# Staging of the second expert's first weight layer, and the two heads' masked logits, in a fused linear-attention and routed-FFN kernel

### What does this kernel compute?

```
# gated linear attention, B=4, H=8, S=768, D=48
for t in range(S):
    state = alpha[:, :, t, :, None] * state + einsum('bhd,bhe->bhde', k[:, :, t], v[:, :, t])
    y[:, :, t] = einsum('bhd,bhde->bhe', q[:, :, t], state)
x = y.transpose(0, 2, 1, 3).reshape(3072, 384)

# 8 experts, one per row: D=384, F=1024
logits = normalised(x) @ normalised(expert_emb).T / tau
expert_idx = argmax(logits); gate_w = softmax(logits)[expert_idx]
for e in range(8):
    out[mask_e] = gate_w[mask_e] * (relu(x[mask_e] @ w1[e]) @ w2[e])

# dense layer: w_in 384x2048, w_out 2048x384
h = out @ w_in
return where(h > 0, h, exp(min(h, 0)) - 1) @ w_out
```

### What does the change do?

Two things. First, the second expert's w1 is no longer read twice by GpSimd: SyncE reads it once, raw, behind the loads of the first two row tiles; ScalarE rounds it in two halves, one after the ReLU of tile 0 and one after that of tile 1, and GpSimd subtracts as before. SyncE's read of the first expert's w2, which was issued beside its w1, is now issued behind the first two row tiles too. Second, each of the two mask or copy steps of a round, two instructions over one bank each, becomes one over two neighbouring banks.

```
+        banks = [ctx.enter_context(nc.psum_tensor(f"bank{i}", [P, n * COLS], F32))
+                 for i, n in ((0, 1), (1, 1), (2, 1), (3, 2), (5, 1), (6, 2))]
+        bank = [t[:, i * COLS:(i + 1) * COLS] for t in banks for i in range(t.shape[1] // COLS)]
+        a_banks = [banks[5], banks[3]]
...
                 if kind == "M":
...
-                    for h in range(2):
-                        last = ve.tensor_tensor(asb[i][:, h, :, :], a_bank(i, h)[:, 0:HC * P].rearrange("p (c t) -> p c t", t=P),
-                                                causal[:, :].unsqueeze(1).to_broadcast([P, HC, P]), ALU.mult)
-                    return last
+                    both = a_banks[i][:, :].rearrange("p (h x) -> p h x", h=2)[:, :, 0:HC * P]
+                    return ve.tensor_tensor(asb[i][:, :, :, :], both.rearrange("p h (c t) -> p h c t", t=P),
+                                            causal[:, :].unsqueeze(1).unsqueeze(1).to_broadcast([P, 2, HC, P]), ALU.mult)
...
                 if kind == "C1":
...
-                    for h in range(2):
-                        last = ac.activation(asb[1][:, h, :, :].rearrange("p c t -> p (c t)"), a_bank(1, h)[:, 0:HC * P], ACT.Copy)
-                    return last
+                    return ac.activation(asb[1][:, :, :, :].rearrange("p h c t -> p h (c t)"),
+                                         a_banks[1][:, :].rearrange("p (h x) -> p h x", h=2)[:, :, 0:HC * P], ACT.Copy)
...
+        def upper_copy(ac, i):
+
+            if i == 0:
+                peA.wait(ac, "Tq0", PAIRS - 1)
+                ac.wait_ge(s_raw1[0], 16)
+            cols = slice(i * KD * F // 2, (i + 1) * KD * F // 2)
+            ac.activation(parts_of(1)[0][:, cols], raw[0][:, cols], ACT.Copy).then_inc(s_up, 1)
+
         def lower_part(po, e, x):
             upper, lower = parts_of(e)
             cols = W12[x]
-            po.wait_ge(s_raw[x], 16 * e)
-            po.wait_ge(s_hi[x], 16 * e)
+            if (e, x) == (1, 0):
+                po.wait_ge(s_raw1[0], 16)
+                po.wait_ge(s_up, 2)
+            else:
+                po.wait_ge(s_raw[x], 16 * (e - 1 + x))
+                po.wait_ge(s_hi[x], 16 * (e - 1 + x))
...
             e = expert_at(po, 1)
-            for x in range(2):
-                upper_load(po, 1, e, x)
-                raw_load(po, e, x, s_raw)
+            upper_load(po, 1, e, 1)
+            raw_load(po, e, 1, s_raw)
...
             e = expert_at(sp, 0)
-            for x in range(2):
-                raw_load(sp, e, x, s_raw0)
+            raw_load(sp, e, 0, s_raw0)
+            second = expert_at(sp, 1)
             rows = [sp.snap(e * REGION + t * P) for t in range(EARLY)]
             for b in range(PARTIAL):
                 sp.wait_ge(s_scat[b], 16 * C)
             for t in range(EARLY):
                 load(t, rows[t])
+            raw_load(sp, e, 1, s_raw0)
+            sp.wait_ge(s_w, 1)
+            raw_load(sp, second, 0, s_raw1)
...
-            d(("Re1", 0), ("He0", 0), ("He1", 0), ("Re0", 1), ("Re1", 1), ("He0", 1), ("He1", 1))
+            d(("Re1", 0))
+            upper_copy(ac, 0)
+            d(("He0", 0), ("He1", 0), ("Re0", 1), ("Re1", 1))
+            upper_copy(ac, 1)
+            d(("He0", 1), ("He1", 1))
```

More of the change, by code:

```diff
@@ L241, in build @@
             assert x[0] <= nc.sbuf_usable_end
-        bank = [ctx.enter_context(nc.psum_tensor(f"bank{i}", [P, COLS], F32)) for i in range(8)]
+        banks = [ctx.enter_context(nc.psum_tensor(f"bank{i}", [P, n * COLS], F32))
+                 for i, n in ((0, 1), (1, 1), (2, 1), (3, 2), (5, 1), (6, 2))]
+        bank = [t[:, i * COLS:(i + 1) * COLS] for t in banks for i in range(t.shape[1] // COLS)]
+        a_banks = [banks[5], banks[3]]
         s_const = sem("s_const")
@@ L254, in build @@
         s_raw0 = [sem(f"s_raw0_{x}") for x in "12"]
+        s_raw1 = [sem("s_raw1_1")]
+        s_up = sem("s_up")
         s_raw = [sem(f"s_raw{x}") for x in "12"]
```

### Where does the old version spend its time?

How to read it: one execution, slowest core, us unless ns; L and a number is a source line. 1 busy time by engine, 2 the same in 40 slices (tenths; PEclk the granted TensorE clock), 3 DMA queues, 4 the chain that set the end, 5 groups by cost and what they waited for, 6 DMA issues and landing times. The chain is left out here.

```text
span 896.8 us, 16120 instructions
## 1 busy us (share of the span) xinstructions
PE 870.6 (97%) x5725; PEld 777.6 (87%) x5725; DVE 435.2 (49%) x827; ACT 324.8 (36%) x711; POOL 285.7 (32%) x278
## 2 busy tenths in 40 slices
PE   8999999898999999999999999999999999999996
PEld 6888887787899899899888989999999899999985
DVE  7889898851222222223235545445445445445442
ACT  4576667632222222222232223333223233323222
POOL 3235655437455764474708202002002002002001
PEclk9999999999999999999999999999999999999998
DMA  9977774478897888846717002002002002000000
GB/s 151 165 140 137 165 153 113 182 258 282 260 313 249 257 273 264 264 113 206 203 38 243 20 1 71 0 1 72 1 1 71 1 1 71 1 0 27 10 1 35
DMA packets 140974, 107.91 MB, mean 120 GB/s; under 512 B 103354, under 2 KB 129074, under 8 KB 140898
## 3 DMA queue, kind: packets, MB, share of 16 engines
q0 software_dynamic: 25696, 66.09, 23.3%
q1 hardware_dynamic: 115202, 40.79, 20.6%
HBM read 89.51 MB, written 17.35 MB: 119 GB/s over the span
## 5 line engine op out<-in xcount | busy, mean ns | idle before, releaser
L1446 POOL DMA_INDIRECT out<-of,idi x24 | 26.7, 1113 | 365.0 <-ACT of L1552 301.8
L1262 PE MATMUL bank<-WX,hdTh 128*128 (+1 forms) x496 | 128.7, 340 | 0.5 <-PEq L443 0.5
L1488 PE MATMUL bank<-xT_h,wi_h 128*128 128x512 f32 x288 | 114.1, 396 | 0.0
L1488 PE MATMUL bank<-xT_l,wi_h 128*128 128x512 f32 x288 | 113.6, 394 | 0.0
L1488 PE MATMUL bank<-xT_h,wi_l 128*128 128x512 f32 x288 | 113.3, 394 | 0.0
L1580 DVE TENSOR_SCALAR em<-ee 128x512 f32<-128x512 f32 x96 | 44.9, 468 | 135.9 <-ACT ee L1558 134.7
L1558 ACT ACTIVATE ee<-bank 128x512 f32<-128x512 f32 x96 | 57.5, 599 | 146.0 <-PE bank L1488 144.1
L1246 PE MATMUL bank<-WX,xdTh 128*128 (+1 forms) x372 | 101.7, 409 | 4.5 <-POOL WX L1180 3.7
L1180 POOL TENSOR_TENSOR WX<-raw_w,WX 128x3072 fp32r<-128x3072 f32 x14 | 95.4, 6817 | 29.1 <-DMA WX<-moe_w 19.5
L1561 ACT ACTIVATE g_h<-gg 128x512 fp32r<-128x512 f32 x96 | 60.6, 631 | 115.7 <-DVE gg L1585 114.0
L1589 DVE TENSOR_TENSOR g_l<-gg,g_h 128x512 fp32r<-128x512 f32 x96 | 68.2, 710 | 60.2 <-ACT g_h L1561 59.3
(11 more groups left out here) (214 smaller groups left out, 1445.4 us busy)
## 6 DMA issues: line engine op xcount, KB each, us to landing
WX<-moe_w POOLq DMA_DIRECT2D x14, 1536.0 KB, 10.9
raw_w<-moe_w POOLq DMA_DIRECT2D x14, 1536.0 KB, 8.7
xd<-sorted_x SPq DMA_DIRECT2D x31, 193.0 KB, 5.9
sorted_y<-yd SPq DMA_DIRECT2D x31, 192.5 KB, 4.3
xg<-sorted_y SPq DMA_DIRECT2D x6, 770.0 KB, 4.5
nat_a<-alpha SPq DMA_DIRECT2D x32, 144.0 KB, 3.8
nat_k<-k SPq DMA_DIRECT2D x32, 144.0 KB, 3.5
nat_q<-q SPq DMA_DIRECT2D x32, 144.0 KB, 4.2
```

What stands on the lines that cost most here:

```text
L1262: last = pe.matmul(y_out(t)[:, 0:DM], hdT[a][:, k * P:(k + 1) * P], WX[:, bass.ds(off + (b * WE + KD * F + k * DM), DM)], start=(k == 0 an ...
L1488: last = pe.matmul(bank[4 + i % 2][:, :], a[:, k, w], b[:, k, :], start=(k == 0 and m == 0), stop=(k == KD - 1 and m == 2))
```

### How long did it take before?

| | |
|---|---|
| median of 3 runs | 896.37 us |
| the profiled execution | 898.46 us |
| its span in the trace | 896.8 us |
| TensorE busy | 870.6 us, 97% |
| VectorE busy | 435.2 us, 49% |
| ScalarE busy | 324.8 us, 36% |
| GpSimd busy | 285.7 us, 32% |
| DMA queue of GpSimd (software) | 66.09 MB |
| DMA queue of SyncE (hardware) | 40.79 MB |

### Faster or slower?

Change in run time: -0.67%.

| | before | after |
|---|---|---|
| median | 898.98 us (9 runs, 896.26 to 900.58) | 892.32 us (9 runs, 891.65 to 893.63) |
| ratio after to before | | 0.9933, 95% interval 0.9921 to 0.9946 |
| the profiled execution | 898.46 us | 891.97 us |
| its span | 896.8 us | 890.3 us |

The kernel became 0.7% faster. The nine runs of before include the three of the first table, whose median was 896.37 us; before scatters over 4.3 us, after over 2.0 us. In what follows, before is the old kernel and after the changed one; the hole is the time in which TensorE stands still ahead of the second expert's first tile.

The account below looks back on a forecast made before the run. The prediction took TensorE to bound the kernel from 192 us on, but for one hole; 896.4 - 5.0 (hole) + 2.0 (slip) - 0.4 (mask instructions) = 893.0 us, range 890.5 to 897.0.

Parts of the forecast that it names:

- The step on the hole: Ahead of the second expert's first tile: TensorE's 3.74 us stand-still and 1.27 us of slow matmuls go, 5.0 us gained.
- The step on the price: First expert's w2, read 13 us later, is rounded at some 173 to 175 us on ScalarE: 2.0 us net lost.
- The path named in the prediction: Late w2 rounding delays first ReLU and last gate's exponential, so last scatter and third row tile's load slip; TensorE slack 0.42 us.
- The step on ScalarE being held by the new rounding: On ScalarE: the first half of the new copy may hold it until its data lands; no separate size given.
- The step on the first w1 landing sooner: On ScalarE: its wait of 1.64 us for the first expert's w1 should shrink; no size given for the shrinkage.
- The step on the logits: In the attention rounds: one mask instruction for two saves under a tenth of each pair's 1.01 us, 0.4 us in all.

### Why the gain came, and why the prediction held and was too small

**The main cause.** Before is the old kernel, after the changed one; the hole is the time in which TensorE stands still ahead of the second expert's first tile. GpSimd's subtraction for the second expert's w1, which TensorE needs before that tile, started at 193.77 us instead of 205.31 us, since its raw data and rounded part were on chip before GpSimd was free. TensorE came for the result at about 207 us and the subtraction takes 6.8 us. Put back alone, by making GpSimd wait for two other reads while all reads and roundings stayed as in the new kernel, the late start (205.04 us) brought back an idle time of 4.64 us and slow matmuls behind it, and the kernel took 899.45 us, ratio to the kernel before 1.0012 (1.0001 to 1.0022), where the change has 0.9933 (0.9921 to 0.9946). Within what these runs resolve, this one start time is the whole gain. The early reads with the old logits' instructions gave 893.04 us and ratio 0.9947; the new logits' instructions alone gave 0.9998, and the late read of the first expert's w2 alone 1.0005.

**It is a deadline.** Starts at 193.8 us and at 200.1 us both gave no idle time (892.3 and 892.5 us); starts at 203.4 to 205.3 us gave 3.6 to 4.6 us, with TensorE coming at 206.6 to 208.5 us. The start at 200.1 us came from a kernel in which the DMA still did the rounding and only the raw w1 came early: its one needed read landed 7.9 us after the issue, with three reads in flight, where in the kernel before GpSimd got to work 12.3 us after its first issue, with two needed and four in flight. Whether the need for one read fewer or the lighter traffic did more there was not separated.

**The step on the hole: right in mechanism, too small in size.** The prediction took the wait of 3.74 us and 1.27 us of slow clock from one trace, 5.0 us in all, and had the subtraction start near 197 us; it started at 193.77 us. Between the traces of before and after the two parts are 3.99 us (the start of the transposes to the first matmuls, net of the 0.8 us that stay) and 1.30 us. But the slow clock is not a fixed price. TensorE's granted clock was 0.83 between 207 and 217 us in before's trace and 0.66 in that of the old kernel with the one-instruction logits, behind a wait just as long (3.70 us); there it cost 2.71 us. The two levels are 1.2 and 2.4 GHz, and what differed was how long the lower one lasted. The Trainium skill (TensorE: Matmul & The Clock Gate, What's actually happening) states that the number of slow matmuls after a kernel's start varies between runs of the same kernel. The traces here fit that in kind, 1.30 us against 2.71 us, but behind a wait in mid-kernel and in two kernels that differ in the logits' instructions; two traces of one kernel were not taken. Over all executions the mean granted clock had a median of 0.994 in 19 runs of the kernel before, whose time had a median of 898.13 us, and 0.997 in the nine of after (892.32 us); 0.003 of 893 us is 2.7 us. This is an estimate, and the clock is known to 0.001, so it can be off by about 0.9 us. So of the 5.8 us between these medians some 2.7 us are clock. The parts measured otherwise, 3.99 us of waiting and 0.15 us of logits less 1.05 us of slip (below), make 3.1 us, the rest. The nine runs of before in the result had a median 0.85 us higher (898.98 us), inside the old kernel's own scatter of 4 us.

**The step on the price: the delay came, about half as large and by another path.** The prediction put the slip of the last scatter and the third row tile at 2.0 us, net. The first expert's w2 did land late: ScalarE waited 3.06 us for it and rounded it at 172.02 us, 1.45 us later than before, where 173 to 175 us was forecast. In before's and after's traces the third row tile still came earlier, 190.12 us for 191.39 us. The delay was small, for ScalarE had stood idle for 1.19 us behind this rounding in the kernel before, and the ReLU behind it moved only from 174.52 to 174.70 us; the exponential of the last gate even came at 175.17 us for 175.59 us. And the kernel before had paid there itself: its trace shows the clock at 0.79 between 168 and 176 us, behind a wait of 1.68 us for the first row tile, with six matmuls at 2.45 us where 1.64 us is the full-clock time. Against the old kernel with the one-instruction logits, in whose trace the clock stayed up, the way from the last round's logits to the third row tile is 31.58 us in after (158.54 to 190.12) for 30.53 us: the slip is 1.05 us, and TensorE shows it as a wait of 1.59 us for that ReLU, until 175.41 us. The path named in the prediction cost nothing: it had read 0.42 us ahead of the third row tile as slack of TensorE, but they are idle time, in which TensorE already stood waiting for that tile. In after there is no idle time ahead of it, and the last scatter began at 176.89 us for 177.32 us. Moving w2 alone made 0.66 us of the slip (31.19 us), and in time no difference could be told (ratio 1.0005, 0.9995 to 1.0014).

**The step on ScalarE being held by the new rounding: it did not happen.** The raw w1 had landed before the first ReLUs were done, and the first half, at 175.78 us, had no wait ahead of it. Both halves took 1.49 us each, and between 177 and 190 us TensorE waited for nothing.

**The step on the first w1 landing sooner: it did not.** From SyncE's issue to ScalarE's start on it 8.8 us passed before (151.86 to 160.66 us) and 8.9 us after (151.34 to 160.25 us), though it no longer shared the queue with w2, and ScalarE's wait was 1.64 us and then 1.81 us. What did come sooner are the row tiles: SyncE issued their reads at 163.07 us for 166.54 us, and TensorE had the first tile when it was ready for it.

**The step on the logits: right in kind, too large.** One instruction over two banks took 0.95 us on VectorE for the pair's 1.01 us, and 0.81 us on ScalarE for 0.87 us. TensorE's way through the rounds became 0.1 to 0.2 us shorter, not 0.4 us, and with this part alone the kernel measured 0.9998 (0.9985 to 1.0011). The further 0.45 us between the two traces were there at the first round and are taken as start-up scatter: the kernel with two instructions and only w2 moved began that round at 19.42 us, as early as after. The Trainium skill (ScalarE: Activation LUTs, What ACT_TABLE_LOAD costs, on the time of an ACTIVATE) says that ScalarE's instructions back to back overlap by about 93 ns. The trace nearly agrees: the pair of 0.49 us each took 0.87 us together, an overlap of 0.11 us, and one instruction in their place took 0.06 us less.

**The sum.** Forecast were 3.4 us off 896.4 us and measured 6.7 us off 898.98 us. The direction and the main mechanism were right, and both the gain's clock part and the price were mis-sized, the first too low and the second too high. The time, 892.3 us, lies in the range and close to the 893.0 us forecast, but that closeness is luck in part: the base of 896.4 us was the median of three runs that spread over 3.7 us, and 3.4 us off 898.98 us would have been 895.6 us. A time within 0.5% was held the likelier, with 0.65, and the outcome, 0.7% faster, was given 0.30.

### What carries over to other kernels?

Where the bottleneck engine waits once for a preparation chain, work out the latest start of that chain's last step and see which input misses it; here one read taken early was enough, and everything past the deadline was margin. A wait on TensorE can be worth more than its length (here 3.7 us of waiting cost 1.30 or 2.71 us more), and this surcharge must be taken from several executions, not from one trace. Before a delay on another engine is charged, subtract the idle time that stands right behind it. Read the figure in a row's bracket as waiting already done, not as slack. Compare two traces only over stretches in which neither had a low clock.

### What did the runs show of the hardware?

- A wait of 3.7 us on TensorE was followed by 1.30 us of lost clock in one execution and by 2.71 us in another; a wait of 1.6 to 1.8 us for the first row tile was followed by slow matmuls in two traces (six in 2.45 and in 2.78 us) and by none in a third (1.63 us). The spread of the kernel before goes along with its clock: its 19 executions beside the old kernel with the one-instruction logits ran from 894.7 us of span at a mean clock of 0.995 to 898.9 us at 0.992, and a line fitted through all 19 gives 0.87 us of span for each 0.001 of clock.
- In after, between 168 and 176 us, the time in which SyncE's two reads landed, the 16 DMA engines moved 388 GB/s at a share of 1.02. The Trainium skill (DMA: Bandwidth & Descriptors, Specifications) gives 435 GB/s as the ceiling of the fabric, and this stretch stays below it.
